# Experts' first product with the weights standing: h comes out turned, and w1 is loaded once for each slot

**Trace summary.** The page is one execution under the profiler, slowest core; times in us unless marked ns, Lnnn a source line. Parts: engine busy times, 40 slices in busy tenths (PEclk is TensorE's granted clock), DMA queues, the critical chain, the costliest instruction groups (busy, mean ns, idle before and its releaser), DMA issues. The chain is left out here.

```text
span 1358.9 us, 18020 instructions
## 1 busy us (share of the span) xinstructions
PE 1245.0 (92%) x5962; PEld 792.3 (58%) x5963; DVE 851.5 (63%) x1690; ACT 641.1 (47%) x1082; POOL 554.2 (41%) x624
## 2 busy tenths in 40 slices
PE   4568999999999999999999999897599999999996
PEld 2446756857658668477577576584244444444443
DVE  6999996998998998988879989042211111111110
ACT  3555765775776766856757757340011111111110
POOL 2544662564754654735636636324211211112110
PEclk9667999999999999999999999898699999999998
DMA  7301001101001100100100000012414443251000
GB/s 239 115 9 26 9 26 26 34 9 34 9 25 35 26 24 1 26 25 18 44 24 1 8 9 1 16 68 73 144 33 155 158 149 143 74 190 70 15 14 1
DMA packets 81836, 71.49 MB, mean 53 GB/s; under 512 B 62266, under 2 KB 62266, under 8 KB 81248
## 3 DMA queue, kind: packets, MB, share of 16 engines
q1 hardware_dynamic: 76192, 60.86, 14.0%
q0 software_dynamic: 5568, 9.65, 2.2%
HBM read 62.97 MB, written 11.45 MB: 55 GB/s over the span
## 5 line engine op out<-in xcount | busy, mean ns | idle before, releaser
L728 DVE MAX8 tops<-scores_left 128x8 f32<-128x576 f32 x432 | 307.8, 762 | 0.0
L994 PE MATMUL dense_banks<-weights,h_T 128*128 128x512 f32 x512 | 235.5, 603 | 16.3 <-POOL h_T L434 16.3
L414 POOL TENSOR_TENSOR probs<-scores,probs 128x576 f32<-128x576 f32 x144 | 212.1, 1495 | 69.8 <-ACT probs L525 69.7
L983 PE MATMUL dense_banks<-x_T,weights 128*128 128x256 f32 x1024 | 234.9, 382 | 0.0
L730 DVE MATCH_REPLACE8 scores_left<-tops,scores_left 128x576 f32<-128x576 f32 x288 | 213.7, 757 | 0.0
L983 PEld LDWEIGHTS dense_banks<-x_T,weights 128*128 128x128 f32 x1024 | 189.4, 190 | 36.2 <-issue 13.1
L1136 PE MATMUL dense_banks<-weights,expert_h_T 128*128 x400 | 183.8, 592 | 0.0
L1117 PE MATMUL score_banks<-weights,x_gathered_T 128*128 x400 | 182.7, 600 | 1.0 <-DVE x_gathered_T L871 1.0
L994 PEld LDWEIGHTS dense_banks<-weights,h_T 128*128 128x128 f32 x512 | 93.0, 192 | 121.9 <-issue 95.8
L728 DVE MAX8 tops<-scores 128x8 f32<-128x576 f32 x144 | 102.4, 757 | 79.8 <-ACT scores L539 79.7
L424 POOL TENSOR_SCALAR probs<-probs,reciprocals 128x576 f32<-128x576 f32 x144 | 133.5, 938 | 6.0 <-DVE reciprocals L735 5.9
(11 more groups left out here) (160 smaller groups left out, 1592.0 us busy)
## 6 DMA issues: line engine op xcount, KB each, us to landing
weights<-in_moe_w SPq DMA_DIRECT2D x16, 2048.0 KB, 10.9
y_rows<-y_rows_sb SPq DMA_DIRECT2D x18, 256.0 KB, 2.0
k_rows<-in_k SPq DMA_DIRECT2D x32, 128.0 KB, 2.6
q_rows<-in_q SPq DMA_DIRECT2D x16, 256.0 KB, 3.4
v_rows<-in_v SPq DMA_DIRECT2D x32, 128.0 KB, 2.3
weights<-in_moe_w_in SPq DMA_DIRECT2D x1, 4096.0 KB, 13.0
weights<-in_moe_w_out SPq DMA_DIRECT2D x1, 4096.0 KB, 23.2
k_rows<-in_k SPq DMA_DIRECT2D x16, 32.0 KB, 2.5
```

What stands on the lines that cost most here:

```text
L414: nc.gpsimd.tensor_tensor(ex, SS[:, u % 3, i, :], ex, ALU.subtract).then_inc(s["masked_done"], 1)
L728: V.max(top, src).then_inc(s["tops_done"], 1)
L983: last = MM(HO[:, f % 2, 0:BT], win[:, kd, f * P:(f + 1) * P], XT[:, m % 2, kd, :], start=kd == 0, stop=kd == KD - 1)
L994: last = MM(HO[:, t, :], HS[:, f, t * P:(t + 1) * P], wout[:, f, :], start=f == 0, stop=f == NF - 1)
```

**Old kernel.**

| what | before |
|---|---|
| median of 3 runs | 1360.67 us |
| profiled execution's own time | 1360.97 us |
| its span | 1358.9 us |
| TensorE matmul busy | 1245.0 us, 92% of the span |
| ScalarE busy | 641.1 us, 47% |
| VectorE busy | 851.5 us, 63% |
| first product (L1117), 400 passes | 182.7 us busy |
| second product (L1136), 400 passes | 183.8 us busy |
| chain of work that ended last: L1117, L1136 | 13% and 13% of the span |
| bytes moved by DMA | 71.49 MB, mean 53 GB/s |

**Computes.**

```python
x = attention(q, k, v)                     # 8 heads of 64, top 32 scores of 576
h = x @ w_in; x = (h * np.cos(h)) @ w_out  # 512 -> 2048 -> 512
e_idx = np.argmax(x @ w_gate, axis=1)      # 8 experts
gate_w = softmax(x @ w_gate)[token, e_idx]; eom = sigmoid(x @ w_output_gate)
for e in range(8):
    mask = e_idx == e
    h = np.maximum(x[mask] @ w1[e], 0.0)   # 512 -> 1024
    ye = h @ w2[e]                         # 1024 -> 512
    out[mask] = gate_w[mask, None] * eom[mask, e, None] * ye
```

**Modification.** The first product is turned round. Blocks of 128 x 128 of w1 stand, and the 128 turned tokens move: 32 matmuls of 128 columns in place of 8 of 512. Their result is h turned already, so ScalarE writes relu straight into the turned tile; the eight transposes of h and the two copies of VectorE go. w1 is no longer read at an address that depends on the expert: ScalarE's DMA queue loads w1 of each slot into one of two fixed places, two slots ahead; w2 is loaded by expert as before. The semaphore of the second product's weights is waited for ahead of that product, and the order of its steps changes.

```diff
-        HH = sb("expert_h", [P, FE], stack=rt)
...
-        HTP = [HO[:, 1, :], MI[:, 0, :]]
+
+        W1 = [WALL[:, i * HALF_W:i * HALF_W + KD * FE].rearrange("p (k f) -> p k f", k=KD) for i in range(2)]
+        w1_v = w1.rearrange("e (k p) f -> e p k f", p=P)
...
-            def load_expert(e, half):
+            def load_w2(e, half):
                 base = half * HALF_W
-                sp.dma_start(WALL[:, base:base + KD * FE].rearrange("p (k f) -> p k f", k=KD), w1_v[e]).then_inc(s["experts_loaded"], 16)
                 sp.dma_start(WALL[:, base + KD * FE:base + HALF_W].rearrange("p (f n) -> p f n", f=FEB), w2_v[e]).then_inc(s["experts_loaded"], 16)
...
-            load_expert(0, 0)
+            sp.dma_start(W1[0], w1_v[0]).then_inc(w1_loaded[0], 16)
+            load_w2(0, 0)
             for t in LAST:
                 store_rows(t)
-            sp.wait_ge(s["experts_loaded"], 32)
+            sp.wait_ge(s["experts_loaded"], 16)
             sp.wait_ge(s["xgT_filled"], 1)
-            load_expert(1, 1)
+            load_w2(1, 1)
...
-                    sp.wait_ge(s["experts_loaded"], e * 32)
-                    load_expert(e, half)
+                    sp.wait_ge(s["experts_loaded"], e * 16)
+                    load_w2(e, half)
...
             def relu(sl, half):
                 act.wait_ge(s["eh_done"], sl * 2 + (half + 1))
-                wait(act, s["ehT_done"], (sl - 1) * 2 + (half + 1))
-                nc.scalar.activation(HH[:, half * 512:(half + 1) * 512], SPB[:, half, :], ACT.Relu).then_inc(s["relu_done"], 1)
+                wait(act, s["slot_done"], sl)
+                nc.scalar.activation(HT[:, half * 4:half * 4 + 4, :].rearrange("p a n -> p (a n)"), SPB[:, half, :],
+                                     ACT.Relu).then_inc(s["relu_done"], 1)
+
+            def load_w1(sl, i):
+
+                e = act.value_load(es_i[0:1, bass.ds(sl, 1)], min_val=0, max_val=E - 1)
+                act.dma_start(W1[i], w1_v[e]).then_inc(w1_loaded[i], 16)
 
             def scale_y(sl, a, a2, turn):
                 act.wait_ge(s["slot_done"], sl + 1)
@@ -698,16 +705,23 @@
                     act.wait_ge(out_stored[a2], turn * 16)
                 nc.scalar.activation(YO[:, a2, :], HO[:, 0, :], ACT.Copy,
                                      scale=TB[:, a, 1:2].bitcast(F32)).then_inc(s["y_scaled"], 1)
-            for sl in range(5):
+            act.wait_ge(s["xgT_filled"], 1)
+            act.wait_ge(s["table_ready"], 1)
+            load_w1(1, 1)
+
+            def slot(sl, j, turn, more):
                 relu(sl, 0)
                 relu(sl, 1)
-                scale_y(sl, sl % 4, sl % 2, None if sl < 2 else sl // 2)
+                if more:
+                    load_w1(sl + 2, j % 2)
+                scale_y(sl, j % 4, j % 2, turn)
+            for sl in range(3):
+                slot(sl, sl, None if sl < 2 else sl // 2, True)
             with act.Fori(0, (SLOTS - 5) // 4) as i:
-                for j in range(4):
-                    sl = i * 4 + (5 + j)
-                    relu(sl, 0)
-                    relu(sl, 1)
-                    scale_y(sl, (5 + j) % 4, (5 + j) % 2, i * 2 + (5 + j) // 2)
+                for j in range(3, 7):
+                    slot(i * 4 + j, j, i * 2 + j // 2, True)
+            for sl in range(SLOTS - 2, SLOTS):
+                slot(sl, sl, sl // 2, False)
...
-            def copy_hT(sl, half):
-                dve.wait_ge(s["ehT_done"], sl * 2 + (half + 1))
-                wait(dve, s["slot_done"], sl)
-                V.tensor_copy(HT[:, half * 4:half * 4 + 4, :].rearrange("p a n -> p (a n)"), HTP[half]).then_inc(s["ehT_copied"], 1)
             copy_xT(0)
-            copy_hT(0, 0)
-            copy_hT(0, 1)
             copy_xT(1)
             with dve.Fori(1, SLOTS - 1) as sl:
-                copy_hT(sl, 0)
-                copy_hT(sl, 1)
                 copy_xT(sl + 1)
-            copy_hT(SLOTS - 1, 0)
-            copy_hT(SLOTS - 1, 1)
...
-            def first_product(sl, expert, half, kds):
-                if half == 0 and kds[0] == 0:
-                    pe.wait_ge(s["experts_loaded"], expert * 32 + 32)
+            def first_product(sl, i, turn, half):
+
+                if half == 0:
+                    pe.wait_ge(w1_loaded[i], turn * 16 + 16)
                     pe.wait_ge(s["xgT_copied"], sl + 1)
                     wait(pe, s["relu_done"], sl * 2)
-                for kd in kds:
-                    last = MM(SPB[:, half, :], XGT[:, kd, :], WALL[:, bass.ds(expert % 2 * HALF_W + (kd * FE + half * 512), 512)],
-                              start=kd == 0, stop=kd == KD - 1)
-                if kds[-1] == KD - 1:
-                    last.then_inc(s["eh_done"], 1)
-
-            def turn_hidden(sl, half):
-                pe.wait_ge(s["relu_done"], sl * 2 + (half + 1))
-                wait(pe, s["ehT_copied"], (sl - 1) * 2 + (half + 1))
                 for j in range(4):
                     f = half * 4 + j
-                    last = TR(HTP[half][:, j * P:(j + 1) * P], HH[:, f * P:(f + 1) * P], ident[:])
-                last.then_inc(s["ehT_done"], 1)
+                    for kd in range(KD):
+                        last = MM(SPB[:, half, j * P:(j + 1) * P], W1[i][:, kd, f * P:(f + 1) * P],
+                                  XGT[:, kd, :], start=kd == 0, stop=kd == KD - 1)
+                last.then_inc(s["eh_done"], 1)
 
             def second_product(sl, expert, fs):
                 if fs[0] == 0:
+                    pe.wait_ge(s["experts_loaded"], expert * 16 + 16)
                     wait(pe, s["y_scaled"], sl)
                 for f in fs:
                     if f % 4 == 0:
-                        pe.wait_ge(s["ehT_copied"], sl * 2 + (f // 4 + 1))
+                        pe.wait_ge(s["relu_done"], sl * 2 + (f // 4 + 1))
                     last = MM(HO[:, 0, :], HT[:, f, :], WALL[:, bass.ds(expert % 2 * HALF_W + (KD * FE + f * DM), DM)],
                               start=f == 0, stop=f == FEB - 1)
                 if fs[-1] == FEB - 1:
@@ -1140,26 +1139,22 @@
 
             pe.wait_ge(s["table_ready"], 1)
 
-            def slot(sl, j, turn, more):
+            def slot(sl, j, fours, more):
+
+                first_product(sl, j % 2, fours * 2 + j // 2, 0)
+                first_product(sl, j % 2, fours * 2 + j // 2, 1)
                 expert = pe.value_load(es_i[0:1, bass.ds(sl, 1)], min_val=0, max_val=E - 1)
-
-                first_product(sl, expert, 0, (0, 1, 2, 3))
-                first_product(sl, expert, 1, (0, 1))
-                turn_hidden(sl, 0)
-                first_product(sl, expert, 1, (2, 3))
-                second_product(sl, expert, (0, 1))
-                turn_hidden(sl, 1)
-                second_product(sl, expert, (2, 3, 4))
+                second_product(sl, expert, (0, 1, 2, 3))
                 if more:
-                    transpose_x(sl + 1, (j + 1) % 4, turn)
-                second_product(sl, expert, (5, 6, 7))
+                    transpose_x(sl + 1, (j + 1) % 4, fours + (j + 1) // 4)
+                second_product(sl, expert, (4, 5, 6, 7))
```

More of the change, by code:

```diff
@@ L250, in build @@
                  "table_written rows_ready ids_cleared experts_loaded xgT_filled xgT_copied "
-                 "eh_done relu_done ehT_done ehT_copied slot_done y_scaled tri_done oh_ready "
+                 "eh_done relu_done slot_done y_scaled tri_done oh_ready "
                  "pe_waits pool_waits").split()
@@ L258, in build @@
         out_stored = [sem(f"out_stored{i}") for i in range(2)]
+        w1_loaded = [sem(f"w1_loaded{i}") for i in range(2)]
         gathered = [sem(f"gathered{i}") for i in range(4)]
@@ L319, in _ @@
             sp.dma_start(wout, w_out.rearrange("(f p) n -> p f n", p=P)).then_inc(s["ld_wout"], 16)
-            w1_v = w1.rearrange("e (k p) f -> e p k f", p=P)
             w2_v = w2.rearrange("e (f p) n -> e p f n", p=P)
-            def load_expert(e, half):
+            def load_w2(e, half):
                 base = half * HALF_W
-                sp.dma_start(WALL[:, base:base + KD * FE].rearrange("p (k f) -> p k f", k=KD), w1_v[e]).then_inc(s["experts_loaded"], 16)
                 sp.dma_start(WALL[:, base + KD * FE:base + HALF_W].rearrange("p (f n) -> p f n", f=FEB), w2_v[e]).then_inc(s["experts_loaded"], 16)
@@ L1159, in _ @@
                 for j in range(1, 5):
-                    slot(i * 4 + j, j, i + (j + 1) // 4, True)
+                    slot(i * 4 + j, j, i, True)
             for sl in range(SLOTS - 4, SLOTS):
-                slot(sl, sl, (sl + 1) // 4, sl < SLOTS - 1)
+                slot(sl, sl, 0, sl < SLOTS - 1)
 _INS = ["q", "k", "v", "moe_w_in", "moe_w_out", "moe2_w_gate", "moe2_w_output_gate", "moe2_w1", "moe2_w2"]
```

**Predicted.** TensorE, without a gap, was taken to set the expert stage's pace. 1360.7 us less 15.0 us over 25 slots, plus 1 us for slot 1's load, gave 1346.7 us; predicted 1347 us, range 1339 to 1359 us.

**After the run.** Run time went down by 1.1%.

The changed kernel took 1345.01 us, the median of 4 runs (1343.9 to 1346.09); the kernel before took 1361.09 us in 4 runs (1356.54 to 1361.6). The ratio is 0.9889, with a 95% interval of 0.9866 to 0.9913: faster by 1.1%, 15 to 16 us less.

The account below looks back on a forecast made before the run.

Parts of the forecast that it names:

- Price of the transposes, 0.87 us a slot: Expert stage, TensorE: eight transposes of h removed from each slot; four hold TensorE 0.44 us, so eight hold it 0.87 us.
- The new form costs 0.27 us a slot: First product: 64 passes of 128 columns at 0.1116 us take 7.14 us against 6.87 us before, 0.27 us more.
- Period 14.45 us, 15.0 us off in all: Expert stage: 0.60 us less for each slot, period 14.45 us after 15.05, over 25 slots 15.0 us less.
- The loads come in time: Loads of w1 by slot: issued in the middle of a slot, landing after 10.9 us, wanted about 20 us later.
- 1 us for slot 1's load: Slot 1's w1 load, asked for as slot 0 begins with 2 MB of w2, is tight; 1 us added.
- A 2 MB load lands after 10.9 us: Landing time of a 2 MB load, taken from the profile before, to judge whether w1 comes in time.
- The way to the other side: Expert stage: 2 MB more a slot delays loads or TensorE's instructions 1 us each, 25 us in all, 1372 us; slower 0.13.

**Why the prediction was right.**

The forecast was 1347 us, in a range of 1339 to 1359; 1345.0 was measured. The main cause: eight transposes of h that each of the 25 slots (128 tokens of one expert) no longer makes. TensorE is the pace of the expert stage and has no gap in it, so their 0.87 us came off each of 25 slots. With eight transposes that nobody reads put back into each slot of the changed kernel it took 1.0048 times the kernel before, 21.6 us more than without them. Without its transposes and VectorE's copies of them the kernel before took 0.9838 times its time, 22 us less. The copies of VectorE that went with them freed an engine that was not waited for: with the transposes back and the copies still gone, the whole 21.6 us were lost.

Point by point:

- *Price of the transposes, 0.87 us a slot.* Right: 0.88 by both experiments, from periods of 15.33 against 14.45 us and of 15.05 against 14.17.
- *The new form costs 0.27 us a slot.* Right: 64 passes of 128 columns, priced from passes of the same form in the dense layer at 0.1116 us, were measured at 0.1117. The kernel before without its transposes has a period of 14.17 us, the changed one 14.45. The reason was tested too: with 64 moving columns in place of 128 a pass still took 0.111 us, so columns do not set it. Passes with a block half as wide, 64 columns standing, start 0.064 us apart in the attention part, which points to the load of the block as what sets the pass; that those passes overlap is not ruled out. At 128 moving columns, a quarter of a wide pass or 0.107 us by columns, block and columns are nearly even. The Trainium skill ("TensorE: Matmul & The Clock Gate", section "LDWEIGHTS (loading the stationary operand)") has the load at columns / 1.2 in ns, by which 107 ns is the estimate for 128; the trace agrees within 5% where the granted clock was 1.00.
- *Period 14.45 us, 15.0 us off in all.* Right: 14.45 measured, 13.8 us over the 23 periods between slot 1 and the last, 15.2 with the two ends.
- *The loads come in time.* Right: with 23 of the 25 loads of w1 left out the period stayed at 14.46 us; with the 24 that ScalarE issues made twice, 375 GB/s, it stayed at 14.45.
- *1 us for slot 1's load, which is issued together with 2 MB of w2 and wanted 14 us later.* This step missed: nothing was lost. Slot 1's first product starts at 986.27 us, right behind slot 0's last pass of the second product. Yet the load was as slow as feared. It was issued at 969.27 us and landed after 14.0 us, at 983.3. It was 3.0 us early because slot 0 was long: slot 0's first product ran at a mean granted clock of 0.73 and took 9.74 us in place of 7.15, so slot 1 began 17.05 us after slot 0. At the full clock it would have begun near 983.7 us, about 0.4 us after the landing; this is an estimate from the numbers above. So the room was as thin as the prediction held, and most of the 3.0 us came from a slow clock that it did not reckon with: that part is luck. With the loads of w1 doubled, slot 1 did wait, 2.6 us.
- *A 2 MB load lands after 10.9 us.* This is the median of two kinds. In the kernel before the loads of w1 landed after a median of 8.2 us and those of w2, queued right behind them, after 13.6. The loads of w1 in the changed kernel landed after a median of 8.2.

Without the term of 1 us the sum is 1345.7 us; 1345.0 was measured. Such closeness is more than the runs can show, since those of the kernel before lie between 1356.54 and 1361.6 us. The difference between the traces of the two kernels, 15.2 us in the expert stage against 15.0 worked out, is the better witness.

The way to the other side, 1 us of delay for each slot from 2 MB more of traffic, did not come: in the changed kernel no slot waited for w1.

**What to carry to other kernels.**

Where TensorE's passes follow each other without a gap, a change is priced by the distance of starts, not by busy time or by the mean duration of a record: the 64 narrow passes are records of 277 ns that start 0.112 us apart. Look for a stretch of the same kernel that already has the new form and take its price there. Turning a product round so that it comes out transposed cost little here, 0.28 us a slot, with 128 columns moving for each block of weights; with 64 a pass would cost as much and do half the work. The gain is the transposes that go, and if none go it is a loss, here of 6 to 7 us. An extra load was free where it was asked for more than a slot ahead of need: a DMA share of 0.6 left TensorE undisturbed, and so did 0.98 once the stage was under way. The place to look at is the first load of a stage, which is queued beside others and has the least time: look up its own landing time, as the median of all loads hides it (14.0 us here, against 8.2).

**What the runs showed of the hardware.**

- A float32 pass with a new 128 x 128 block of weights took 0.111 us with 64 moving columns and 0.112 with 128, at a granted clock of 1.00. At 0.50 (1.2 GHz) it took 0.214 us (64 passes in 13.68 us): the pass slowed down with the clock. By the rule of the Trainium skill ("TensorE: Matmul & The Clock Gate", section "LDWEIGHTS (loading the stationary operand)"), columns / 1.2 in ns, the load would take 107 ns for 128, an estimate. In these runs this holds at the full clock and is half of what was measured at the lower level; the measurement decides.
- The first product after a wait of about 15 us for the gathered rows ran wholly or partly at the lower clock in every kernel: the mean granted clock from 965 to 985 us lay between 0.50 and 0.90. With 128 columns it took 9.74 us at a mean granted clock of 0.73 in the changed kernel; in the one run with 64 columns the clock stayed at 0.50 for all of its 13.68 us and rose during the second product. In later slots of that kernel the same narrow passes ran at 1.00. Whether the narrower passes held the clock down in slot 0 was not tried apart.
- TensorE kept its pace while the DMA engines moved 372 to 375 GB/s beside it for 240 us at a share of 0.98.
- A 2 MB load with another of 2 MB queued just ahead of it landed after a median of 13.6 us, the one ahead after 8.2 (kernel before).
